# Random-feature attention with two folded feed-forward layers: the whole projection in row halves, and the weight product in one piece between the projections

## What was changed

The tails' 128-row matmul is replaced by two 64-row ones that add into the same slot: the second head's first of all, the first head's last, which waits for the other's completion (`tail_done`). The projection's matrix is needed only once per half, so `phi_raw` shrinks to a third and is loaded ahead of k. The weight product goes in two parts of twelve per block, both between the K and the Q projection (after numerators A), and none in the second half of a pair.

```diff
-        phi_raw = sb("phi_raw", [P, 3, FEAT])
+        phi_raw = sb("phi_raw", [P, FEAT])
...
+            sp.dma_start(phi_raw[:, :], w_phi).then_inc(phi_loaded, 16)
             sp.dma_start(k_raw[0][:, :], kT[0]).then_inc(k_loaded[0], 16)
-            sp.dma_start(phi_raw[:, :, :], w_phi).then_inc(phi_loaded, 16)
             sp.dma_start(q_raw[0][:, :], qT[0]).then_inc(q_loaded[0], 16)
...
-            def project(src):
+            def project(src, made):
+                def chunk(h, c):
+                    rows = slice(h * HEAD_DIM, (h + 1) * HEAD_DIM)
+                    slot = CHUNKS * h + c if c < CHUNKS else 2 * CHUNKS
+                    return pe.matmul(ps_proj[:, slot, :], src[rows, c * P:(c + 1) * P], phi_raw[rows, :],
+                                     start=(c == 0 or (h, c) == (1, CHUNKS)), stop=True, skip_group_check=True)
+
+                chunk(1, CHUNKS).then_inc(tail_done, 1)
                 for c in range(CHUNKS):
-                    for h in range(2):
-                        rows = slice(h * HEAD_DIM, (h + 1) * HEAD_DIM)
-                        pe.matmul(ps_proj[:, CHUNKS * h + c, :], src[rows, c * P:(c + 1) * P], phi_raw[rows, h, :],
-                                  start=(c == 0), stop=True, skip_group_check=True)
-                return pe.matmul(ps_proj[:, 2 * CHUNKS, :], src[:, FULL:WIDE], phi_raw[:, 2, :], start=True, stop=True)
+                    chunk(0, c)
+                    chunk(1, c)
+                pe.wait_ge(tail_done, made)
+                return chunk(0, CHUNKS)
...
-                project(k_raw[s]).then_inc(kproj_done, 1)
+                project(k_raw[s], 2 * n + 1).then_inc(kproj_done, 1)
...
-                project(q_raw[s]).then_inc(qproj_done, 1)
+                project(q_raw[s], 2 * n + 2).then_inc(qproj_done, 1)
...
-            def second_half(n, s, turn, w=None):
+            def second_half(n, s, turn):
...
                 kv_sign(0, s)
-                if w:
-                    w_product(*w)
...
-            def w_product(m, part, parts=4):
+            def w_product(m, part):
...
-                n = len(steps) // parts
+                n = len(steps) // 2
...
             first_half(3, 1, 1, (0, 0))
-            second_half(3, 1, 1, (0, 1))
+            second_half(3, 1, 1)
             with pe.Fori(2, PAIRS // 2) as i:
-                first_half(2 * i, 0, i, (i - 2, 2))
-                second_half(2 * i, 0, i, (i - 2, 3))
+                first_half(2 * i, 0, i, (i - 2, 1))
+                second_half(2 * i, 0, i)
                 first_half(2 * i + 1, 1, i, (i - 1, 0))
-                second_half(2 * i + 1, 1, i, (i - 1, 1))
+                second_half(2 * i + 1, 1, i)
...
-    phi_blocks = np.zeros((P, 3, FEAT), w_phi.dtype)
...
+    phi_twice = pack(np.concatenate([w_phi, w_phi]))
```

More of the change, by code:

```diff
@@ L333, in attention @@
         v_loaded = [sem(f"v_loaded{s}") for s in range(2)]
+        tail_done = sem("tail_done")
         kproj_done = sem("kproj_done")
@@ L553, in w_product @@
                                      start=(i == 0 and k == 0), stop=(i == 2 and k == KF1 - 1))
-                if part == parts - 1:
+                if part == 1:
                     last.then_inc(wp_done, 1)
@@ L566, in _ @@
             first_half(3, 1, 1, (0, 0))
-            second_half(3, 1, 1, (0, 1))
+            second_half(3, 1, 1)
             with pe.Fori(2, PAIRS // 2) as i:
-                first_half(2 * i, 0, i, (i - 2, 2))
-                second_half(2 * i, 0, i, (i - 2, 3))
+                first_half(2 * i, 0, i, (i - 2, 1))
+                second_half(2 * i, 0, i)
                 first_half(2 * i + 1, 1, i, (i - 1, 0))
-                second_half(2 * i + 1, 1, i, (i - 1, 1))
-            w_product(KF1 - 2, 1, 2)
+                second_half(2 * i + 1, 1, i)
+            w_product(KF1 - 2, 1)
             first_numerators(PAIRS - 1)
-            w_product(KF1 - 1, 0, 2)
+            w_product(KF1 - 1, 0)
             last_numerators(PAIRS - 1)
-            w_product(KF1 - 1, 1, 2)
+            w_product(KF1 - 1, 1)
         @block.vector
@@ L1160 @@
     v_tail = v_tail.reshape(PAIRS, P, 2, HEAD_DIM)
-    phi_blocks = np.zeros((P, 3, FEAT), w_phi.dtype)
-    for h in range(2):
-        rows = slice(h * HEAD_DIM, (h + 1) * HEAD_DIM)
-        phi_blocks[rows, h] = w_phi
-        phi_blocks[rows, 2] = w_phi
+    phi_twice = pack(np.concatenate([w_phi, w_phi]))
     w3 = pack(moe_w3.T.reshape(KF1, P, KF1, P).transpose(2, 1, 0, 3).reshape(KF1, P, W_CHUNK))
@@ L1185 @@
     arrays = {
-        "qT": qT, "kT": kT, "v_full": v_full, "v_tail": v_tail, "w_phi": phi_blocks, "w3": w3, "w_out": w_out,
+        "qT": qT, "kT": kT, "v_full": v_full, "v_tail": v_tail, "w_phi": phi_twice, "w3": w3, "w_out": w_out,
         "w_units": w_units, "w_out2": w_out2, "identity": np.eye(P, dtype=np.float32),
```

## What the kernel has to compute

```python
def phi(x):
    proj = np.einsum('bhsd,df->bhsf', x, w_phi)              # 64 -> 128 features
    proj = proj - np.max(np.abs(proj), axis=-1, keepdims=True)
    return np.concatenate([np.exp(proj), np.exp(-proj)], axis=-1)
q_p, k_p = phi(q), phi(k)
kv = np.einsum('bhsf,bhsd->bhfd', k_p, v); z = np.sum(k_p, axis=2)
num = np.einsum('bhsf,bhfd->bhsd', q_p, kv)
den = np.einsum('bhsf,bhf->bhs', q_p, z)[..., None] + 1e-06
x = num / den                                                # as (2304 tokens, 512)
x = ((x @ w1) * (x @ w2) @ w3) @ w_out                       # 512 -> 1024 -> 1024 -> 512
h = x @ w_in; r = np.maximum(h, 0.0); out = (r * r) @ moe2_w_out   # 512 -> 2048 -> 512
```

## The kernel as it stood

| | us |
|---|---|
| median of 3 runs | 927.06 (927.02 to 932.57) |
| profiled execution | 926.82 |
| its span | 925.0 |
| PE matmuls busy | 900.7 (97%) |
| PE weight loads busy | 796.7 (86%) |
| DVE busy | 584.9 (63%) |
| ACT busy | 409.3 (44%) |
| POOL busy | 219.4 (24%) |

### One profiled run, no edit

The page is one execution under the profiler, slowest core; times in us unless marked ns, Lnnn a source line. Parts: engine busy times, 40 slices in busy tenths (PEclk is TensorE's granted clock), DMA queues, the critical chain, the costliest instruction groups (busy, mean ns, idle before and its releaser), DMA issues. The chain is left out here.

```text
span 925.0 us, 15179 instructions
## 1 busy us (share of the span) xinstructions
PE 900.7 (97%) x5712; PEld 796.7 (86%) x5712; DVE 584.9 (63%) x732; ACT 409.3 (44%) x675; POOL 219.4 (24%) x222
## 2 busy tenths in 40 slices
PE   6889999999989999999999999999999999999998
PEld 6768787777679999999999998989889888989897
DVE  3554545454467666666666678776777776666652
ACT  3534543444443445344534464444544344634433
POOL 0100000000336324432353216322143222213100
PEclk9999999999999999999999999999999999999999
DMA  6544345352441112311331232321133212132201
GB/s 188 158 117 138 100 129 147 109 154 83 153 162 35 52 44 102 115 46 46 114 114 46 69 136 86 121 90 48 62 144 114 92 46 91 46 119 87 69 23 69
DMA packets 62023, 89.32 MB, mean 97 GB/s; under 512 B 29840, under 2 KB 40464, under 8 KB 61200
## 3 DMA queue, kind: packets, MB, share of 16 engines
q1 hardware_dynamic: 61968, 88.58, 29.3%
HBM read 74.26 MB, written 14.30 MB: 96 GB/s over the span
## 5 line engine op out<-in xcount | busy, mean ns | idle before, releaser
L851 PE MATMUL banks<-xc,wc 128*128 128x384 f32 x2016 | 411.3, 339 | 7.7 <-PEq L291 3.5
L851 PEld LDWEIGHTS banks<-xc,wc 128*128 128x128 f32 x2016 | 360.2, 189 | 31.5 <-issue 6.6
L931 ACT COPY s<-banks 128x384 f32<-128x384 f32 x144 | 69.1, 480 | 236.7 <-PE banks L851 236.7
L155 POOL TENSOR_TENSOR w_raw<-w_raw 128x256 f32<-128x256 f32 x48 | 37.3, 778 | 442.5 <-DMA w_raw<-in_w_units 442.5
L1042 DVE TENSOR_TENSOR c<-s,banks 128x384 f32<-128x384 f32 x144 | 79.5, 552 | 95.1 <-PE banks L851 60.7
L186 DVE TENSOR_TENSOR wc<-w_raw,wc 128x1024 fp32r<-128x1024 f32 x96 | 117.9, 1236 | 23.9 <-ACT wc L180 23.9
L1051 DVE TENSOR_TENSOR pg<-c,pg 128x384 fp32r<-128x384 f32 x120 | 93.9, 788 | 44.2 <-ACT pg L938 43.4
L895 PE MATMUL banks<-wprod_hi,pg 128*128 128x512 f32 x432 | 113.0, 393 | 0.0
L895 PE MATMUL banks<-wprod_lo,pg 128*128 128x512 f32 x432 | 112.2, 393 | 0.0
L938 ACT CAST pg<-c 128x384 fp32r<-128x384 f32 x120 | 61.9, 515 | 93.9 <-DVE c L1099 55.4
L873 PE MATMUL banks<-pg,wprod_hi 128*128 128x256 f32 (+1 forms) x384 | 97.8, 338 | 1.0 <-DVE pg L1051 1.0
(11 more groups left out here) (68 smaller groups left out, 930.5 us busy)
## 6 DMA issues: line engine op xcount, KB each, us to landing
w_raw<-in_w_units SPq DMA_DIRECT2D x48, 384.0 KB, 3.9
wo_raw<-in_w_out SPq DMA_DIRECT2D x24, 512.0 KB, 3.5
w_raw<-in_w_units SPq DMA_DIRECT2D x48, 128.0 KB, 3.9
k_raw<-in_kT SPq DMA_DIRECT2D x16, 320.0 KB, 3.0
q_raw<-in_qT SPq DMA_DIRECT2D x16, 320.0 KB, 3.9
stage<-r_dram SPq DMA_DIRECT2D x32, 144.0 KB, 3.0
x_raw_dram<-stage SPq DMA_DIRECT2D x16, 288.0 KB, 3.5
x_raw<-x_raw_dram SPq DMA_DIRECT2D x3, 1536.0 KB, 6.6
```

Of the source, the lines that this page charges most:

```text
L851: last = pe.matmul(bank, ff.wc[u % 2][:, w, i, k * P:(k + 1) * P], x[:, a, k, :], start=(i in (P1, P2, P5) and t == 0 and k == 0), stop=(t ...
L931: act.copy(out[:, :], y_bank).then_inc(copied, 1)
```

## Timing with the edit

Run time went down by 0.81%.

The changed kernel took 921.59 us (median of 6 runs, 919.40 to 923.51), the kernel before beside it 928.31. The ratio is 0.9919, with a 95% interval of 0.9892 to 0.9946: 0.8% faster, as far as forecast (919.7, range 917.0 to 925.4). The two later repeats of the unaltered changed kernel gave 0.9945 (0.9925 to 0.9965) and 0.9915 (0.9892 to 0.9938). The profiled execution took 919.40, span 917.6, against 926.82 and 925.0.

What follows compares the result with a forecast made beforehand. TensorE (PE) was taken as by far the busiest engine. Savings of 3.9 us (pairs 0 to 4), 10 x 0.30 (pairs 5 to 14) and 0.21 (K of pair 15) sum to 7.1: 926.8 - 7.1 = 919.7 us, range 917.0 to 925.4.

Steps and rivals of the forecast that it cites:

- The projection: Each projection on PE: ten paired half-matmul steps take 1.30 us instead of 1.51, saving 0.21.
- Rival (a): Projection: the last tail piece gets no partner, 0.21 lost in some 27 projections, 925.4 us; chance 0.12.
- rival (b): Projection: the tail_done wait empties the array each time, 1.64 us instead of 1.51, total 929.0; chance 0.06.
- The move: Steady pairs, where PE is full: moving six products into the first half costs 0.12 us per pair.
- The gaps: Pairs 3 and 4, PE's waits before the Q projection: twelve products fill idle time, forecast -3.3 us.
- Rival (c): Pairs 3 and 4 give nothing, their gap being a DMA chain moving with PE; 922.2 us, chance 0.09.
- the prediction's second step: Pair 4: by the kv copy that DVE's wc work waits for, zk comes about 2.45 us earlier, Q at 66.6.
- The handover: Attention to feed-forward: a chain from x's load, moving by what is saved up to numerators A of pair 15.
- rival (d): The handover hangs on numerators B of pair 14: 1.2 us more, 920.9; chance 0.09.
- Rival (e): The half clock after the handover doesn't occur: up to half of 3.4 us faster, 918.0; chance 0.08.

Runs made afterwards that it cites:

- Experiment 4: The changed kernel with the projection's row halves one after the other instead of alternating; 941.34 us, one run.
- experiment 3: The changed kernel with the tail_done wait and the first head's tail put behind the first two chunks instead of last; 932.70 us, one run.
- move-only kernel: The kernel before with the weight product in parts of twelve, but its whole-row projection tail kept; 924.62 us, ratio 0.9969.
- experiment 10: The kernel before with POOL made to wait for the inverse of den between its first and second sum; 927.21 us, ratio 1.0001.

## Afterwards

### Why the prediction was right

**The projection (forecast 1.30, measured 1.32).** The steps of 0.11, the pairing and the change of 0.31 carried over: narrow windows show two loads in each of ten steps, the last pair of them 1.00 after the first, and the numerators 0.32 behind that. These two roundings are the 0.02 over the sum. Experiment 4 shows the pairing, and experiment 3 that the tail_done wait costs 0.32 where it isn't covered; in its place the last step is as short as the others. Rival (a) and the slower rival (b) fall with it: the pair shrank by 0.40. (b) had put an exposed wait at 1.64, as two steps more and a release of 0.12; exposed, the block was 1.63, by two steps more and 0.11.

**The move (forecast +0.12 per pair, measured -0.04 alone).** The mechanism was right and the term mis-sized: twelve products cost 0.08 more than two times six and not 0.13, and the transposes give about 0.12 back. I took the transposes' block from a row in which it stood behind products and kept its length, while its loads shrink from 1.02 to 0.91 behind values. On top of the new projection the move saved 0.01 per pair where +0.12 was forecast, and the projection saved 0.39 per pair instead of 0.42; over ten pairs that is the 1.0 us by which pairs 5 to 14 gained more than forecast. No transposes waited for zq there, and the den chain kept up: in the changed kernel it reaches its inverse at 161.29, before the next K projection begins at 162.33.

**The gaps (forecast -3.3, measured -1.95, then -3.0 and -3.5 in the repeats).** The products fill the gap. How much is left depends on when den's round trip lands, which the prediction took as one fixed chain from one execution. Rival (c), no gain, is refuted by the move-only kernel: its pairs 3 and 4 take 31.1 instead of 32.5, and its K projection of pair 15 comes 1.41 earlier than before. Two steps failed in the first profiled execution. In pair 3 the chain was to come 1.04 earlier with numerators B of pair 2, that is with the inverse at 47.36, but its den load was issued at 46.58 (46.22 before) and the inverse came at 48.15. In pair 4 zk was to follow the kv copy and what ACT does behind it, and the den DMA decided instead (63.11). In the repeats the prediction's second step held: ACT's wc decided in the first, and came together with den in the second.

**The handover (forecast: moves with numerators A of pair 15).** It moved by 2.07 more. The prediction saw that the chain runs through x's load, POOL, den and DVE, and rival (d) did not happen: den's store, later behind K than before, still let its load go right after x landed (232.21 behind 232.03). The step that failed is to take the length of the chain, 30.48, over from the one execution: in it an instruction of 0.17 took 1.65, and the prediction did not see that. With the inverse free, the kernel before has 28.79 (experiment 10) and the changed one 28.41 to 28.66, so the change itself moves the handover by 0.1 to 0.4 more than K of pair 15, near the 0.2 forecast, and the rest of the 2.07 was luck.

**The clock.** Rival (e) had the half-clock stretch behind the handover vanish. It did not. The windows of the changed kernel, which answer to the earlier trace rows:

```profile
240.00:260.00 20.00, 16.21 (x84) 13.35 (x83) 12.49 (x17) 8.87 (x14) 8.80 (x9) 0.87 0.26 83
...
248.00:252.00 4.00, 4.00 (x15) 4.00 (x16) 1.92 (x3) 3.16 (x5) 0.83 (x2) 0.57 0.38 131
...
256.00:260.00 4.00, 2.72 (x12) 2.42 (x11) 3.17 (x5) 0.51 (x1) 0.00 (x0) 0.78 0.25 70
```

In this execution there are two such stretches instead of one, and the feed-forward's 1.1 us more lie beside the second; the repeats have the first alone (from 256 to 260 us their clock is 1.00). The medians of the changed kernel stand 2.2, 4.3 and 4.2 us above its three profiled executions, for which late den arrivals, the race and such stretches are all candidates; their shares in unprofiled executions were not measured. So the mechanism is checked on profiled executions, and the forecast's 919.7 lies 1.9 under the first median.

### What to carry to other kernels

In this kernel half-array matmuls that alternate between row halves load their weights two at a time, so a full-array matmul in between costs two changes of shape (0.31 us each) and its own step (0.11); turning it into two halves at the ends of the stream pays, if the wait between them has enough matmuls in front of it. Work without dependencies is worth most where an engine waits, and nothing was lost here by moving it within a full stretch, but look at what its old neighbour does then. Before believing a gain at a point where two engines race, look for instructions that take ten times their usual time, and repeat the profile.

### What the runs showed of the hardware

Two DVE instructions that read SBUF, the inverse of den (0.17 us alone) and the split of w3 (1.22), are held when they start just behind a POOL sum of 1.8 us: the inverse to about the sum's end (1.52 to 1.75 in five executions, 0.11 to 0.35 behind the sum's start), the split to 2.85 and 2.90 (0.08 and 0.03 behind). In four executions the inverse started up to 0.22 ahead of the sum or together with it and took 0.17. The reciprocal (0.21) and `w_prod_lo`, which reads PSUM (0.69), were not held. Why these two go free, no run here isolates. Freeing the inverse in one way (POOL waiting ahead of all its sums) got the split held, in another it did not.

Den's small store and load: with the 512 KB piece issued 1.2 to 1.4 us ahead of it, the load could go 3.8 to 4.9 us behind the store in the three executions of the changed kernel; without the piece, 1.6 to 2.3 us.
